# Routing products of an attention and mixture-of-experts kernel, padded to 128 rows and 128 columns

**Trace summary.** The page is one execution under the profiler, slowest core; times in us unless marked ns, Lnnn a source line. Parts: engine busy times, 40 slices in busy tenths (PEclk is TensorE's granted clock), DMA queues, the critical chain, the costliest instruction groups (busy, mean ns, idle before and its releaser), DMA issues.

```text
span 316.8 us, 7242 instructions
## 1 busy us (share of the span) xinstructions
PE 273.6 (86%) x2814; PEld 215.3 (68%) x2814; DVE 206.5 (65%) x853; ACT 93.2 (29%) x220; POOL 91.2 (29%) x105
## 2 busy tenths in 40 slices
PE   7999999344555699999999999999989999999882
PEld 3999999333444477767767677777767777776472
DVE  4764789977898587787787787788784100312164
ACT  1621443100000122422331342242252343443452
POOL 5001010000006003273372461552646373501400
PEclk9999999855555599999999999999999999999997
DMA  7999932120040220040140140140132310000117
GB/s 217 396 418 422 419 113 81 54 85 1 2 134 26 61 84 16 22 144 10 27 144 3 37 141 3 36 138 7 36 96 83 113 59 7 6 3 4 39 42 281
DMA packets 15281, 31.77 MB, mean 100 GB/s; under 512 B 2832, under 2 KB 8848, under 8 KB 14224
## 3 DMA queue, kind: packets, MB, share of 16 engines
q1 hardware_dynamic: 12112, 28.01, 24.8%
q0 software_dynamic: 2560, 2.79, 3.2%
q10 hardware_dynamic: 576, 0.52, 0.5%
HBM read 26.30 MB, written 5.01 MB: 99 GB/s over the span
## 4 chain that ended last, share of the span: by engine, by line
PE 64%; DVE 23%; issue 3%; POOL 3%; DMA 3%; ACT 2%; DVEq 0%; ACTq 0%; POOLq 0%
PE psum L548 19%; PE psum L556 19%; PE psum L451 4%; DVE feats L1174 4%; PE psum L655 3%; PE psum L465 3%; DVE feats L998 2%; PE psum L643 2%; PE psum L436 2%; PE psum L575 2%; POOL kq_sb L404 1%; PE psum L598 1%; POOL slot_logits_by_token L414 1%; DVE x L1087 1%; PE psum L665 1%
## 5 line engine op out<-in xcount | busy, mean ns | idle before, releaser
L404 POOL DMA_INDIRECT kq_sb<-x_by_token,tokens x40 | 42.5, 1063 | 111.1 <-DVE tokens L1153 95.4
L875 ACT ACTIVATE v_flat<-psum 128x544 f32<-128x544 f32 x64 | 39.8, 624 | 95.8 <-PE psum L548 95.8
L414 POOL DMA_INDIRECT slot_logits_by_token<-kq_sb,tokens x40 | 41.7, 1042 | 55.7 <-ACT kq_sb L897 45.6
L1174 DVE TENSOR_TENSOR feats<-digit_pad,steps 128x640 bf16<-128x640 int16 (+3 forms) x94 | 43.8, 504 | 0.3
L548 PE MATMUL psum<-kq_sb 128*128 128x272 f32 x128 | 39.8, 426 | 1.3 <-ACT kq_sb L868 0.9
L556 PE MATMUL psum<-v_flat,kq_sb 128*128 128x272 f32 x128 | 39.2, 414 | 0.0
L556 PE MATMUL psum<-v_flat 128*128 128x272 f32 x128 | 37.9, 411 | 0.4 <-ACT v_flat L875 0.4
L548 PE MATMUL psum<-kq_sb,v_flat 128*128 128x272 f32 x128 | 37.1, 407 | 0.4 <-ACT kq_sb L918 0.4
L548 PEld LDWEIGHTS psum<-kq_sb 128*128 128x128 f32 x128 | 23.0, 198 | 6.2 <-issue 2.1
L548 PEld LDWEIGHTS psum<-kq_sb,v_flat 128*128 128x128 f32 x128 | 22.4, 190 | 4.9 <-issue 0.8
L556 PEld LDWEIGHTS psum<-v_flat 128*128 128x128 f32 x128 | 22.2, 190 | 5.0 <-ACT v_flat L875 1.5
(11 more groups left out here) (236 smaller groups left out, 453.7 us busy)
## 6 DMA issues: line engine op xcount, KB each, us to landing
u_sb<-u SPq DMA_DIRECT2D x8, 1024.0 KB, 18.6
kq_sb<-wts SPq DMA_DIRECT2D x8, 512.0 KB, 4.5
v_flat<-wts SPq DMA_DIRECT2D x8, 512.0 KB, 4.5
kq_sb<-qT SPq DMA_DIRECT2D x4, 512.0 KB, 8.2
x_by_token<-x SPq DMA_DIRECT2D x4, 512.0 KB, 3.2
kq_sb<-kT SPq DMA_DIRECT2D x3, 512.0 KB, 7.4
v_flat<-v SPq DMA_DIRECT2D x3, 512.0 KB, 8.1
out<-x SPq DMA_DIRECT2D x6, 256.0 KB, 3.1
```

What stands on the lines that cost most here:

```text
L404: pool.indirect_dma_start(out=xg[0:rows, b, :], out_offset=None, in_=x_dram, in_offset=bass.IndirectOffsetOnAxis(ap=tokens[0:rows, which, ...
L414: pool.indirect_dma_start(out=l2_dram, out_offset=bass.IndirectOffsetOnAxis(ap=tokens[0:rows, which, b:b + 1], axis=0), in_=l2_now[0:rows, ...
L875: act.activation(hT[:, f % 2].rearrange("p (b t) -> p b t", b=2), psum[:, 2 + 2 * (f % 2):4 + 2 * (f % 2), 0:HALF], ACT.Relu)\
L1174: dve.tensor_tensor(above[:, a * P:z * P].rearrange("p (g j c) -> p g j c", j=shape[2], c=side), digit_pad[:, a * side:z * side].rearrange ...
```

**Old kernel.**

- median of 3 runs: 319.39 us (318.04 to 326.93)
- the profiled execution, its span: 318.87 us, 316.8 us
- PE, DVE, ACT, POOL busy in the span: 86%, 65%, 29%, 29%
- 60 to 90 us (first phases, no network): PE, DVE busy, PE clock: 12.26 us, 24.38 us, 0.51
- 90 to 130 us: PE, DVE busy, PE clock: 31.69 us, 30.61 us, 0.73
- 130 to 245 us (phases with the network): PE, DVE busy, PE clock: 112.13 us, 90.54 us, 1.00
- 245 to 317 us (last experts, soft mixture): PE, DVE busy, PE clock: 61.54 us, 18.00 us, 0.97

**Computes.**

```python
# 4352 tokens, 8 experts, cap = 544
logits = x @ w_gate
order = np.argsort(-logits.flatten())
for idx in order:
    tok, e = idx // E, idx % E
    if assigned[tok] >= 0 or counts[e] >= cap:
        continue
    assigned[tok] = e
    counts[e] += 1
for e in range(E):
    mask = assigned == e
    out[mask] = np.maximum(x[mask] @ w1[e], 0) @ w2[e]
# then the soft mixture: logits2 = out @ phi, two softmaxes, 32 slots, 8 experts
```

**Change tried.** The cap, pick, flag-sum and base products use all 128 rows and 128 columns of the array. The pick matrices get 128 columns, with zeros beyond column J; the cap product's weights are all of `ones_h`; the flag sums take all 128 rows of `flags` and weights `ones_low` that are zero beyond row 32 or 64; `above_row` is set to zero once and read whole. The products of the first two phases' direct levels and `pick_members` stay in 32 or 64 columns. Four memsets on VectorE are added at the start, and two selects on GpSimd there write 4 x 128 and 2 x 128 columns, not 128 and 128.

```diff
-        pick4 = sb("pick4", [P, 4, 32], F16)
-        pick2 = sb("pick2", [P, 2, 64], F16)
+        pick4 = sb("pick4", [P, 4, P], F16)
+        pick2 = sb("pick2", [P, 2, P], F16)
+        ones_low = sb("ones_low", [P, 2, P], BF16)
...
-            pool.affine_select(out=pick4[:], in_=ones_f[:].rearrange("p (c j) -> p c j", c=4),
-                               pattern=[[-1, 4], [-4, 32]], compare_op=ALU.is_equal, fill=0.0, base=0,
+            pool.affine_select(out=pick4[:], in_=ones_f[:].unsqueeze(1).to_broadcast([P, 4, P]),
+                               pattern=[[-1, 4], [-4, P]], compare_op=ALU.is_equal, fill=0.0, base=0,
...
-                                       (pick2w, pick2)[w][:, c, :], listed[:, w, q:HI:2, c],
+                                       (pick2w, pick2)[w][:, c, 0:LO], listed[:, w, q:HI:2, c],
...
-                        pe.matmul(psum[0:J, 0, 0:EXPERTS], ones_h[:, 0:J], minus_cap[:], start=True, stop=False)
+                        pe.matmul(psum[:, 0, 0:EXPERTS], ones_h[:], minus_cap[:], start=True, stop=False)
                         for c in range(side):
-                            mm = pe.matmul(psum[0:J, 0, 0:EXPERTS], pick[:, c, :],
+                            mm = pe.matmul(psum[:, 0, 0:EXPERTS], pick[:, c, :],
...
-                            pe.matmul(psum[:, 1, METS:METS + EXPERTS + 1], ones_b[0:2 ** DIGITS[d], :],
-                                      flags[0:2 ** DIGITS[d], d, :], start=d == 0, stop=False)
+                            pe.matmul(psum[:, 1, METS:METS + EXPERTS + 1], ones_low[:, DIGITS[d] - 5, :],
+                                      flags[:, d, :], start=d == 0, stop=False)
...
-                        pe.matmul(psum[:, 1, METS:METS + EXPERTS + 1], ones_b[0:J, :], flags[0:J, l, :],
+                        pe.matmul(psum[:, 1, METS:METS + EXPERTS + 1], ones_low[:, DIGITS[l] - 5, :], flags[:, l, :],
...
-                pe.matmul(psum[:, 0, BASE:BASE + EXPERTS], ones_h[0:J, :], above_row[0:J, :], start=True, stop=True)\
+                pe.matmul(psum[:, 0, BASE:BASE + EXPERTS], ones_h[:], above_row[:], start=True, stop=True)\
...
+            step(dve.memset(above_row[:], 0.0))
+            step(dve.memset(ones_low[:], 0.0))
+            step(dve.memset(ones_low[0:64, 1], 1.0))
+            step(dve.memset(ones_low[0:32, 0], 1.0))
...
-                    noted(dve.tensor_scalar(pick2w[:], pick2[:], float(P), None, ALU.mult))
+                    noted(dve.tensor_scalar(pick2w[:], pick2[:, :, 0:LO], float(P), None, ALU.mult))
```

More of the change, by code:

```diff
@@ L373, in _ @@
                 .then_inc(S["grid_ready"], 1)
-            pool.affine_select(out=pick4[:], in_=ones_f[:].rearrange("p (c j) -> p c j", c=4),
-                               pattern=[[-1, 4], [-4, 32]], compare_op=ALU.is_equal, fill=0.0, base=0,
+            pool.affine_select(out=pick4[:], in_=ones_f[:].unsqueeze(1).to_broadcast([P, 4, P]),
+                               pattern=[[-1, 4], [-4, P]], compare_op=ALU.is_equal, fill=0.0, base=0,
                                channel_multiplier=1).then_inc(S["consts"], 1)
-            pool.affine_select(out=pick2[:], in_=ones_f[:].rearrange("p (c j) -> p c j", c=2),
-                               pattern=[[-1, 2], [-2, 64]], compare_op=ALU.is_equal, fill=0.0, base=0,
+            pool.affine_select(out=pick2[:], in_=ones_f[:].unsqueeze(1).to_broadcast([P, 2, P]),
+                               pattern=[[-1, 2], [-2, P]], compare_op=ALU.is_equal, fill=0.0, base=0,
                                channel_multiplier=1).then_inc(S["consts"], 1)
```

**Forecast.** TensorE was taken to bound the five phases with the network (112.13 of 115 us busy). About 1.5 us a phase made 7.7 us, of which 5 us were taken: 314.4 us, range 311.5 to 317.8.

**Outcome.** New time over old: 0.985, so faster.

| | before | after |
|---|---|---|
| median of the runs | 318.88 us (6 runs) | 314.79 us (314.21 to 315.89, 6 runs) |
| the profiled execution, its span | 318.87 us, 316.8 us | 315.75 us, 313.7 us |
| 130 to 245 us: PE, DVE busy | 112.13 us, 90.54 us | 109.24 us, 91.74 us |

The ratio of the times is 0.985, with a 95% interval of 0.9814 to 0.9887: the padded kernel is 1.1% to 1.9% faster. It is taken from the fast runs alone (one of the six of before, 326.93 us, was slow), so it is not the quotient of the two medians.

The account below looks back on a forecast made before the run.

Parts of the forecast that it names:

- The sum for a phase: Phases with the network: equal array sizes save about 1.5 us in each, 7.7 us over five phases.
- both reasons for a discount: VectorE's list work follows the counts closely, and the gather can become a wait; so 5 us of 7.7 were taken.
- 0.10 us at each entry and exit plus the flag sums: Per phase: about 5 x 0.19 us, 0.1 us at the fourth level, 0.33 us at five flag sums, 0.19 us at the last.
- Full-size pick products cost no more: Pick products on TensorE: assumed to cost 0.025 us each at full size, like a full-size counting product.
- The rival: Full-size loads of mostly zero weights cost 0.06 us more for some 26 products a phase; time stays at 319.5 us.
- the gather would take back part: Turning of gathered rows (L585): about 1.0 us a phase saved behind the gather's start in the fourth level can become a wait.
- VectorE's list work follows the counts closely in some levels: VectorE's work for the lists in some levels: a reason not to expect all 7.7 us; no size of its own.
- The first two phases were to give 0.3 us: The two phases without the network wait on VectorE and give perhaps 0.3 us together.
- the start-up nothing: The additions at the start fall where VectorE waits for data anyway.

**Why the prediction was right, and where it was not.**

The forecast was 314.4 us, 311.5 to 317.8, and 314.79 us was measured. The sum for a phase held, and so did both reasons for a discount: TensorE waited for the gather, and VectorE's work followed the counts too closely. What was not forecast is that TensorE's clock rose later.

Main cause of the gain: before the change, TensorE lost about 0.10 us each time it went from a product in one array size to one in another, and again on the way back. With equal sizes a cap product holds the chain 0.01 us and not 0.12, the network product behind the picks takes 0.56 us and not 0.66, and the five flag sums take 0.12 us and not 0.46. With the cap and pick products at 64 columns in every level, the cap product still took 0.12 us behind a 128-column neighbour and 0.02 us behind a 64-column one, so it is the change of size that costs. The Trainium skill, "TensorEngine Tiling (Array Packing)", section "Tiling Modes", says under its key properties that changing the tiling mode drains the TensorE. A loss at each change of size fits that; no trace here shows the drain itself, and the 0.10 us each way is this case's own number.

- **The saving of a phase, forecast at 1.5 us, was right.** It was worked out as 0.10 us at each entry and exit plus the flag sums; its terms as stated add up to 1.57 us, and to 7.85 us over five phases where it says 7.7. With the wait on the gather removed (one gather of five left out), a phase took 23.08 us where it had taken 24.56 us: 1.48 us less. That is net of the 0.15 us that VectorE holds back, told below.
- **Full-size pick products cost no more.** Four of them took 0.10 us at 32 columns and 0.10 us at 128. The rival, that loads of mostly zero weights eat the gain, is out.
- **That the gather would take back part was right.** The gather starts at the fourth level and takes its own time; what TensorE saves behind its start turns into a wait where the gathered rows are turned. Those waits went from 0.4 to 4.4 us. The padded phases took 23.68, 24.21, 23.73 and 23.52 us in place of 23.08, so 2.82 us of 4 x 1.48 = 5.92 us were lost, about half. With four gathers in place of five the padded kernel took 312.03 us, and 1.91 of the 2.82 us came back; the rest lies in the two phases at the one wait that stayed.
- **A wait of 4.4 us is not 4.4 us of time.** VectorE runs the phase's tail meanwhile. With one gather less the waits fell by 3.3 us and these four phases by 1.91 us; with the flag sums padded alone, a phase with a short wait kept its whole saving.
- **That VectorE's list work follows the counts closely in some levels was right too.** The list work is what VectorE does for the next gather between the counts of a level. With one gather left out, the counting products of the third and fifth levels hold the chain 0.27 and 0.52 us where they held it 0.22 and 0.42 us before, so some 0.15 us a phase is lost behind VectorE. In the padded kernel with all gathers it is more. Its levels, from the member ranks to the last digit, take 18.44 us against 18.00 us with one gather less (in the first of the four phases). Of these 0.44 us, 0.21 us are lost in the first level, whose first network product starts late behind the late gather. The other 0.23 us lie in the second and third: an operation of the list work takes 0.53 us and not 0.30 us, the flags behind it come late, and the digit product holds the chain 0.14 us and not 0.00 us. That operation takes 0.52 to 0.53 us in all four phases of the padded kernel, and with one gather less only in the phase behind a wait. So leaving out a gather took away part of VectorE's delay as well, and no run separates the two. Why the operation takes longer is open: each time it ends within 0.06 us of the end of a write of rows to DRAM by GpSimd, but an overlap with such a write did not always lengthen it, and before the change it took 0.45 to 0.47 us in three phases of four without holding TensorE up.
- **The first phase with the network saved less than forecast.** The forecast gave each of five phases the same. This one saved 0.65 us (25.29 to 24.64 us). TensorE's granted clock rises in it from 1.2 to 2.4 GHz, and after the change it stayed low longer: from 110 to 115 us it was 0.84 before and 0.66 after. By these clocks it rose at about 111.6 us and 113.4 us, 1.9 us and 3.0 us into the phase, and 1.1 us more at half the clock costs about 0.55 us (an estimate from these numbers). In the kernel of before with one gather less the same stretch had 0.54 and the phase took 27.47 us. Whether the padding or chance moved the rise is open, with one profile of each kernel.
- **The first two phases were to give 0.3 us, the start-up nothing.** From the first mask to the third phase's mask it took 43.65 us before (62.62 to 106.27) and 43.36 us after (63.41 to 106.77). The routing began 0.79 us later in the profiled execution of after. Its 16 warm-up products took 6.55 us where before they took 5.63 us; other kernels with the same additions had 5.41 to 6.11 us, so the additions alone do not explain it, and variation from run to run is the likelier cause. It is in part why the two profiled spans differ by 3.1 us and the times by 1.1% to 1.9%, 3.6 to 5.9 us: with the 0.79 us added back the spans differ by 3.9 us.

**What to carry to other kernels.**

Where small products of different array sizes are dealt out between large ones, count the changes of size in TensorE's chain and price them from a pair of rows, the same product behind an equal and behind an unequal neighbour; padding with zeros to the neighbour's size removes them, and the padded pick products took no longer here. Before adding up what a shorter engine saves, look for work of fixed length that starts inside the shortened stretch (here the gathers on GpSimd) and see whether its result lands just in time: the saving ends where that becomes the longer path. A new wait in the profile is not yet lost time: here 4.4 us of waits went with 2.82 us lost. Removing its cause in a run shows how much of it is time, and the phase behind the wait belongs to the sum.

**What the runs showed that was not expected.**

- The gather was so close to the path that a saving of about 1 us behind its start was enough to put it on it: before, the last five gathers cost TensorE 0.4 us of waits together; after, each of the five cost 0.74 to 1.31 us.
- Four pick products in 64 columns took 0.13 us, more than in 32 or 128 columns (0.10 us each). No run took that apart.
